# Relu and square one unit later, turns one step later, and new start steps for eight attention tiles

### What does this kernel compute?

```
attention, B=2, H=8, S=768, D=64, block 32, window 16:
    k_sum = max of k over blocks of 32, v_sum = mean of v over blocks of 32
    scores = [ scale*q@k.T where |i-j| < 16, else -1e9 ;  scale*q@k_sum.T + log(32) ]
    out    = softmax(scores) @ [v ; v_sum]            -> x, 1536 tokens x 512
gated layer: xn = x / rms(x) * rms_g;  x = (silu(xn@w_gate) * (xn@w_val)) @ w_out     (d_ff 1536)
last layer:  r = max(x@w_in, 0);       out = (s*r*r + b) @ w_out2                      (d_ff 2048)
```

### What does the change do?

The relu of a unit and its scaled square take the place that those of the next unit had, each one unit later in the queues of ScalarE and VectorE, and the high and low parts of g come one unit later too. The turns come one step later, the last tile's mean square, inverse root and scaling two steps later, and the bases of five tiles are moved one to three steps earlier. The block maxima of the second batch's keys and the turn of its value sums are two steps earlier.

```diff
-    I_AT, N_AT, WINDOW_AT, T_AT = (3, 5), (3, 3, 5, 5), 8, (5, 5, 7, 7)
+    I_AT, N_AT, WINDOW_AT, T_AT = (3, 5), (3, 3, 5, 5), 8, (6, 6, 8, 8)
     PV_AT, SQ_AT, XG_AT, RED_AT = (10, 0), (10, 0), (11, 4), (11, 1)
-    ONES_AT, EPS_AT, POW_AT, SPREAD_AT, XN_AT = (12, 5), (12, 5), (12, 5), (14, 7), (15, 8)
-
-    BASES = (7, 19, 33, 45, 57, 69, 81, 93)
-    K_AT = (23, 25, 26, 28)
+    ONES_AT, EPS_AT, POW_AT, SPREAD_AT, XN_AT = (14, 5), (14, 5), (14, 5), (16, 7), (17, 8)
+
+    BASES = (4, 17, 31, 44, 56, 69, 81, 93)
+    K_AT = (21, 23, 24, 26)
     FIRST_FULL = ((5, 4), (14, 5))
-    VSUM_AT, V_TURN_AT = (1, 3), 30
+    VSUM_AT, V_TURN_AT = (1, 3), 28
@@ scalar
             for u in range(F2):
                 attention_steps(WIDE_AT + 2 * u)
-                relu(u)
+                if u > 0:
+                    relu(u - 1)
                 attention_steps(WIDE_AT + 2 * u + 1)
-                if u > 0:
-                    g_high(u - 1)
+                if u > 1:
+                    g_high(u - 2)
+            relu(F2 - 1)
+            g_high(F2 - 2)
             g_high(F2 - 1)
@@ vector
                 attention_steps(WIDE_AT + 2 * u)
                 if u % 2 == 0:
                     w_low(SLOT3 + u // 2 + AHEAD)
-                scaled_square(u)
+                if u > 0:
+                    scaled_square(u - 1)
                 attention_steps(WIDE_AT + 2 * u + 1)
-                if u > 0:
-                    g_low(u - 1)
+                if u > 1:
+                    g_low(u - 2)
+            scaled_square(F2 - 1)
+            g_low(F2 - 2)
             g_low(F2 - 1)
             w_low(SLOT4 + AHEAD)
```

### What did one profiled run look like?

One profiled execution on the slowest core, in us unless ns is written; L12 is line 12 of the kernel. 1 busy time (PEld: TensorE's weight loads), 2 busy tenths in 40 slices (PEclk: granted clock), 3 DMA queues, 4 the chain that ended last, 5 costly groups with the idle time before them and its releaser, 6 DMA issues.

```text
span 651.8 us, 9128 instructions
## 1 busy us (share of the span) xinstructions
PE 624.5 (96%) x3225; PEld 505.0 (77%) x3225; DVE 408.3 (63%) x758; ACT 298.1 (46%) x618; POOL 109.3 (17%) x180
## 2 busy tenths in 40 slices
PE   9999999999797977999999999999999999899998
PEld 5799878788575856888888888888878887788886
DVE  7997776554346654946787787773268877643211
ACT  5864543422426443215445445733147777732211
POOL 6735315245234141200000000000000000000000
PEclk9999999899989997999999999999999999999999
DMA  9851632233212121113211113210200113110003
GB/s 316 282 175 50 219 98 78 64 107 137 85 63 72 65 65 40 58 39 123 65 46 52 66 41 120 64 33 0 98 2 32 65 62 132 42 56 1 0 1 129
DMA packets 25292, 52.88 MB, mean 81 GB/s; under 512 B 7584, under 2 KB 11808, under 8 KB 25248
## 3 DMA queue, kind: packets, MB, share of 16 engines
q1 hardware_dynamic: 24096, 50.21, 23.3%
q10 hardware_dynamic: 1152, 2.10, 0.9%
HBM read 49.16 MB, written 3.15 MB: 80 GB/s over the span
## 4 chain that ended last, share of the span: by engine, by line
PE 75%; issue 14%; POOL 6%; ACT 2%; DVE 1%; DMA 1%; SPq 0%; POOLq 0%; ACTq 0%
PE mlp L583 10%; PE mlp L584 10%; PE mlp L585 10%; PE scores L584 4%; PE scores L583 4%; PE scores L585 4%; POOL probs L2047 2%; POOL w_hi L2071 2%; PE mlp L820 2%; PE mlp L819 2%; PE mlp L821 2%; PE attn_out L583 1%; PE attn_out L585 1%; PE attn_out L584 1%; PE turns L536 1%
## 5 line engine op out<-in xcount | busy, mean ns | idle before, releaser
L583 PE MATMUL mlp<-x_hi,w_hi 128*128 128x512 f32 (+1 forms) x192 | 71.8, 374 | 0.0
L1472 DVE TENSOR_TENSOR w_lo<-w_raw,w_hi 128x1024 fp32r<-128x1024 f32 x36 | 49.0, 1362 | 32.3 <-POOL w_hi L2071 32.3
L584 PE MATMUL mlp<-x_lo,w_hi 128*128 128x512 f32 (+1 forms) x192 | 69.2, 361 | 0.0
L585 PE MATMUL mlp<-x_hi,w_lo 128*128 128x512 f32 (+1 forms) x192 | 69.2, 360 | 0.0
L2047 POOL TENSOR_SCALAR probs<-probs,row_inv 128x184 f32<-128x184 f32 x88 | 40.4, 476 | 120.9 <-DVE row_inv L1512 120.9
L583 PE MATMUL mlp<-parts,w_hi 128*128 128x512 f32 x132 | 52.3, 396 | 0.0
L585 PE MATMUL mlp<-parts,w_lo 128*128 128x512 f32 x132 | 52.1, 395 | 0.0
L2071 POOL TENSOR_SCALAR w_hi<-w_raw 128x1024 fp32r<-128x1024 f32 x36 | 47.4, 1320 | 24.8 <-PE attn_out L706 16.8
L1753 DVE TENSOR_TENSOR hid_rounded<-hid,x_rows_rounded 128x1024 fp32r<-128x1024 f32 x16 | 19.4, 1224 | 45.1 <-ACT x_rows_rounded L1261 45.1
L1023 ACT ACTIVATE probs<-probs,neg_max 128x184 f32<-128x184 f32 x88 | 38.5, 442 | 10.4 <-DVE neg_max L1499 9.9
L1128 ACT ACTIVATE w_hi<-w_raw 128x1280 fp32r<-128x1280 f32 x20 | 25.3, 1266 | 37.3 <-PE attn_out L706 21.1
(11 more groups left out here) (318 smaller groups left out, 1596.6 us busy)
## 6 DMA issues: line engine op xcount, KB each, us to landing
w_raw<-in_w_up SPq DMA_DIRECT2D x40, 512.0 KB, 3.6
w_raw<-in_w_down SPq DMA_DIRECT2D x16, 512.0 KB, 3.6
w_raw<-in_w_down SPq DMA_DIRECT2D x8, 384.0 KB, 3.0
w_raw<-in_w_down_pairs SPq DMA_DIRECT2D x6, 512.0 KB, 3.6
qT<-in_q_t SPq DMA_DIRECT2D x11, 256.0 KB, 4.8
kT<-in_k_t SPq DMA_DIRECT2D x4, 464.0 KB, 4.8
kT<-in_k_t SPq DMA_DIRECT2D x4, 400.0 KB, 5.3
v_all<-in_v_win SPq DMA_DIRECT2D x6, 256.0 KB, 7.1
```

Of the source, the lines that this page charges most:

```text
L583: pe.matmul(acc, wh, hi, start=first, stop=False, skip_group_check=onto)
L584: pe.matmul(acc, wh, lo, start=False, stop=False, skip_group_check=onto)
L585: return pe.matmul(acc, wl, hi, start=False, stop=final, skip_group_check=onto)
L1472: dve.tensor_tensor(lo_at(n), raw_at(n), hi_at(n).bitcast(F32), ALU.subtract).then_inc(w_lo_ready, 1)
```

### What were the times without the change?

| | before |
|---|---|
| time, median of 3 runs | 650.62 us (650.02 to 653.58) |
| the profiled execution | 653.58 us, span 651.8 us, mean granted clock 0.987 |
| TensorE busy | 624.5 us, 96% |
| VectorE busy | 408.3 us, 63% |
| ScalarE busy | 298.1 us, 46% |
| GpSimd busy | 109.3 us, 17% |
| TensorE busy from 55 to 170 us | 113.41 of 115 us |
| TensorE busy from 170 to 340 us | 152.02 of 170 us |
| TensorE busy from 400 to 652 us | 246.67 of 252 us |

### Did it help?

The kernel now needs 1.4% less time.

The changed kernel takes 642.4 us (median of 4 runs, 642.0 to 642.78) against 650.92 us for the kernel before; the ratio is 0.9863 with a 95% interval of 0.9838 to 0.9888. It is faster by 8.5 us, not by the forecast 21 us, and its time lies above the forecast range. The profiled execution took 642.78 us, with a span of 640.8 us and a mean granted clock of 0.992 (before 653.58 us, 651.8 us and 0.987).

What follows compares the result with a forecast made beforehand. TensorE was taken to bound the kernel, its waits coming from order, not work. From 650.6 us, 17 us of waits and 4 us of lost clock were subtracted: 629.6, say 630 us, range 625 to 638.

Steps and rivals of the forecast that it cites:

- 17 us less waiting: TensorE's waits before the turns and the last tile's mean square: sum 18 us, less 1 us for new small waits.
- Both turn waits go, less 1 us for new small waits: Wide stage, later tiles: both waits before turning the probabilities, each at most 3.3 us, vanish; 1 us of new waits.
- The waits come from relu's place; with relu(u-1) there, ScalarE and VectorE no longer stop: ScalarE's queue: relu(u) ahead of the exponentials waited 5.43 us, normalisation came 3.28 us late; relu(u-1) needs an already finished product.
- 4 us of lost clock come back: TensorE's granted clock dipped in three 20 us stretches, losing 8.4 us around waits; 4 us counted as regained.
- About 1 us of the last tile's wait stays: Last tile's mean square, two steps later: its square still queues behind the last relu; about 1 us of 3.6 stays.
- The moved bases bring about nothing: First stages: bases move by up to three steps; little waiting there before, so about no gain expected.
- The way to the slower side: TensorE waits 2 us for relu's bank on each of 14 units, giving 658 us; slower had chance 0.02.

### Why was the prediction wrong?

The prediction said 630 us: 17 us less waiting and 4 us less lost clock. The kernel takes 642.4 us. The main cause: TensorE's wait did not go away, it moved from the turns to the instruction between them that the change left at its step, the spread of the previous tile's inverse root. It waited 11.4 us there: 3.8 us at each of two tiles, 2.75 us at a third and 0.99 us at a fourth. With that spread and the scaling behind it moved two steps later, and nothing else, the kernel took 631.1 us. That this is close to the forecast 630 is partly luck: 15.0 us of waiting went and not 17, and all 8.5 us of lost clock came back and not 4.

- **"Both turn waits go, less 1 us for new small waits."** The first half was right: the turns waited 15.9 us before and 0.4 us after. The second half is the step that failed. The spread stands at step 7 after the next base, where the old turn of heads 4 to 7 stood too. In the kernel before the turn at 208.93 us waited 1.77 us and the next 0.70 us, and the spread behind them began at 210.57 us without a wait, just as its root was done (209.97 + 0.54 = 210.51 us). The turns' waits had covered the root's lateness. Moving the turns uncovered it, and the sum counted as gained what only changed its name. The diff showed it: the first numbers of the pairs went up by two, and the second, 7 for the spread, stayed. With the steps of the change but relu and square left in their old places, the kernel took 653.0 us, no less than the kernel before, and 16.5 us of waiting stood at the spread, where the turns had waited 15.9 us. (The sum itself was rounded down: 12.6 + 3.3 + 2.6 is 18.5 us, not 18.)

- **"The waits come from relu's place; with relu(u-1) there, ScalarE and VectorE no longer stop."** Half right. ScalarE's waits for the product that relu reads fell from 36.1 us in the kernel before to 7.7 us, and VectorE's waits for relu from 19.8 to 1.9 us. Moving relu and square alone took the time from 651.84 us to 645.76 us, and the waits of about 2 us before the turns of heads 0 to 3 went. But the sums of heads 4 to 7 were still inverted late, because VectorE stood 2.75 us for the weight that GpSimd rounds only after four normalisings; these waits of VectorE hardly changed, from 32.3 to 29.8 us over the run. With GpSimd rounding the weight first, the changed kernel took 632.0 us and the waits at the spread fell from 3.8 to 1.4 us. Relu was one link of two. In the kernel before, rounding first without anything else gave 655.3 us, no gain: at each of the last two tiles the turns of heads 4 to 7 waited 2.5 us less, and the turns of heads 0 to 3, ahead of them, 1.8 us more.

- **That the root comes in time.** This was never said, only assumed, and the sum put it at nothing. GpSimd's root stood behind four normalisings of 2.52 us together. With the root put ahead of them the kernel took 632.7 us.

- **"4 us of lost clock come back."** By the profiles 3.4 us came back (8.5 lost before, 5.1 after), but that this is near 4 is luck: the 4 us were meant for a run whose waits are gone, and they were not. Where they were, with the spread two steps later, the granted clock was 1.0 over the whole run, and all of the 8.5 us came back.

- **"About 1 us of the last tile's wait stays."** Right: 0.7 us. With its old steps it waited 3.4 us. What that was worth in time was 5.3 us on one chip, where a low clock followed the wait, and not to be seen on another, where none did.

- **"The moved bases bring about nothing."** Probably a little low: with the old bases, key maxima and value sums' turn the changed kernel took 645.4 us, 2 to 3 us more, with 13.8 us of spread waits against 11.4. The intervals overlap, so it is not shown.

- **The way to the slower side**, TensorE waiting for the relu's bank, did not come: no such wait is in the trace after.

A version that beats both: the change, the spread and the scaling at steps 9 and 10 after the next base, and GpSimd rounding the weights of stage 3 ahead of the attention's work. It took 627.1 us (626.71 to 627.25) against 652.6 us on the same chip, ratio 0.9608 (0.9594 to 0.9623).

### What carries over to other kernels?

A wait hides every later wait that ends before it does. Before counting one as gained, look at the next instructions of the same queue and ask when their own operands are ready; where one is ready only as the wait ends, as the root here at 210.51 us for a use at 210.57 us, the wait will stand there next. When parts of a hand-made schedule are moved by steps, move all that share a queue with them: two numbers left behind cost some 11 of some 20 us. And follow a late operand through all its queues, and look again at every use after a repair: rounding the weights first freed two turns of the kernel before and delayed the two ahead of them (655.3 us, no gain), and gave 10 us once relu was moved and the turns came later.

### What did the runs show of the hardware?

Four normalisings on GpSimd (128x184) took 1.60 us when VectorE was idle and 2.52 us when it ran the square and the low part of g beside them. In the changed kernel with the weights rounded first they ran beside VectorE's subtraction and the square that follows it, and took 3.46 us, and the turn behind them waited 0.50 us:

```profile
189.91 1.20 DVE L1475 TENSOR_TENSOR w_lo<-w_raw,w_hi 128x1024 fp32r<-128x1024 f32 x1
190.10 3.46 POOL L2053 TENSOR_SCALAR probs<-probs,row_inv 128x184 f32<-128x184 f32 x4 [9.53 <-DVE row_inv L1515]
```

The Trainium skill, page "SBUF — State Buffer", section "SBUF: two separate sides", says that GpSimd and a VectorE instruction with two SBUF inputs take one shared pair of ports in turn, and that the loser is fully blocked. The direction agrees with the traces: GpSimd lost 0.92 us and 1.86 us beside such instructions. VectorE lost too, its square taking 0.91 us in place of 0.74 us beside the 3.46 us. That it was the ports was not tried by itself.

The clock fell after shorter and longer waits without a plain order. In the kernel before it fell after 1.32 us of idle at 125 us but not after 2.01 us at 202 us; with relu moved alone it did not fall after the same 1.32 us at 125 us, and fell after 2.19 us at 200 us. In two executions of the changed kernel, the wait of 2.75 us at 175 us was followed by the low level in one and not in the other. So the length of the wait alone does not decide it, and what does is not shown here. With the spread two steps later, where no wait in stage 3 is over 1.25 us, the mean granted clock was 1.0. At the low level a 128x512 product took 0.63 us with a new one each 0.43 us, against 0.39 and 0.23 us, about half the rate, for some 2 to 6 us at a time:

```profile
202.35 0.63 PE L584 MATMUL mlp<-x_lo,w_hi 128*128 128x512 f32 x1
202.78 0.63 PE L585 MATMUL mlp<-x_hi,w_lo 128*128 128x512 f32 x1
```

These are of the kernel with relu moved alone. The Trainium skill, page "TensorE: Matmul & The Clock Gate", section "What's actually happening", knows two states, 1.2 and 2.4 GHz; the two rates seen here agree. The scatter of a kernel can go with it: the changed kernel with the last tile's steps put back ran from 643.5 us at a mean clock of 0.994 to 648.6 us at 0.987, the version with almost no waits from 626.7 to 627.3 us. That the clock is the reason was not tried by itself.
